# Attention on one core: query rows interleaved by halves, three value visits, the normalisation on ScalarE and GpSimd, and scores as products of 64 rows with both halves of the keys side by side

### What does this kernel compute?

```python
scores = np.matmul(q, k.transpose(0, 1, 3, 2)) / np.sqrt(64)
psi_rel = np.log1p(np.abs(pos[:, None] - pos[None, :]))
psi_i = np.log1p(np.maximum(pos[:, None], 1.0))
h = np.maximum((psi_rel / psi_i)[..., None] @ w1 + b1, 0.0)
scores = scores + (h @ w2).transpose(2, 0, 1)[None]
attn = np.exp(scores - scores.max(-1, keepdims=True))
attn = attn / (attn.sum(-1, keepdims=True) + 1e-09)
x = np.matmul(attn, v)              # 4 x 8 x 576 x 64
# tokens x (2304 x 512) -> mixture of 8 experts, top 1 -> RMS norm, SiLU-gated feed-forward
```

### What does the change do?

- Queries: high and low parts get tiles of their own (`qhi`, `qlo`), each on 128 partitions with the same 64 rows twice. A half of the keys is now three products over 64 rows (high by high, high by low, low by high); the first half uses partitions 0 to 63 and the second 64 to 127, and the two are issued one after the other.
- Mixed unit: the last 64 rows of the two heads are interleaved in blocks of 16, so that all value products have 144 columns instead of 160 or 128. Its bias comes by eight loads instead of two, and its result leaves by eight stores instead of two.
- The values are visited three times (slots 1, 2 and 4), six blocks of 32 keys each, instead of five times.
- Normalisation: ScalarE only copies the turned-back products (two copies instead of four scaled ones), VectorE's product and second reciprocal go, and GpSimd multiplies by the inverse sums and then adds the logits. Stores follow one pair later.
- Order: VectorE adds the bias of head 1 between its two transposes, ScalarE takes an exponential ahead of the copy of the output, and each transpose has its own semaphore step.

```diff
-    VISITS = (range(0, 3), range(3, 9), range(9, 12), range(12, 15), range(15, NK))
+    R = Q // 2
+    VISITS = {1: range(0, 6), 2: range(6, 12), MIX: range(12, NK)}
...
-    qs = place("a_qs", [P, 2, 2 * 640], f32r)
+    qhi = place("a_qhi", [P, 2, 2 * BLK + 2 * P], f32r)
...
+        if s == MIX:
+            parts = [(0, 2 * BLK), (1, 2 * BLK + P - R)]
+        else:
+            parts = [(h, BLK * h + P * s)]
+        ops = [(a, c, q, k) for a, c in parts for q, k in ((qhi, khi), (qhi, klo), (qlo, khi))]
+        for i, (a, c, q, k) in enumerate(ops):
+            for half in range(2):
+                rows = slice(64 * half, 64 * half + 64)
+                mm = e.matmul(s_ps[:, h, half, 0:HALF], q[rows, u, c:c + P],
+                              k[rows, u, a * S + half * HALF:a * S + (half + 1) * HALF],
                               start=(i == 0), stop=(i == len(ops) - 1))
         mm.then_inc(s_s, 1)
...
+        def store(p, u):
             e.wait_ge(s_xs, sem.at(s_xs, p + 1))
             sem.apart(e, p)
-            for t in range(2, 4):
+            for t in range(MIX):
                 e.dma_start(xd[bass.ds(wrapped(p) % B * S + P * t, P), bass.ds(wrapped(p) // B * P, P)].rearrange("p (h d) -> p h d", h=2),
-                            xp[:, u, t, :, 0:64]).then_inc(s_st1[u], 16)
+                            xp[:, u, t, :, 0:64]).then_inc(s_st[u][0], 16)
             for h in range(2):
-                e.dma_start(xd[bass.ds(wrapped(p) % B * S + BLK, 64), bass.ds(wrapped(p) // B * P + 64 * h, 64)],
-                            xp[64 * h:64 * h + 64, u, MIX, h, 0:64]).then_inc(s_st1[u], 16)
+                for g in range(NG):
+                    at = Q * g + R * h
+                    e.dma_start(xd[bass.ds(wrapped(p) % B * S + BLK + R * g, R), bass.ds(wrapped(p) // B * P + 64 * h, 64)],
+                                xp[at:at + R, u, MIX, h, 0:64]).then_inc(s_st[u][1 + h], 16)
...
+        def normal(p, u):
             e.wait_ge(s_xf, sem.at(s_xf, p + 1))
             sem.apart(e, p)
+            e.wait_ge(s_r, sem.at(s_r, p + 1))
+            sem.apart(e, p)
+            if not isinstance(p, int):
+                e.wait_ge(s_ql, sem.at(s_ql, p + 4))
+                sem.apart(e, p)
+            tiles = xp[:, u, 0:MIX, :, :].rearrange("p t h d -> p (t h) d")
+            mixed = xp[:, u, MIX, :, :].rearrange("p h d -> p (h d)")
+            e.tensor_tensor(tiles, tiles, rinv[:, u, 0:2 * MIX].unsqueeze(2).to_broadcast([P, 2 * MIX, XW]), ALU.mult)
+            e.tensor_scalar(mixed, mixed, rinv[:, u, 2 * MIX:TPP], None, ALU.mult).then_inc(s_xs, 1)
+
             e.wait_ge(s_xs, sem.at(s_xs, p + 1))
             sem.apart(e, p)
-            if not isinstance(p, int):
-                e.wait_ge(s_ql, sem.at(s_ql, p + 3))
-                sem.apart(e, p)
             part = rt.part[:, bass.ds(p % B, 1), :, :].rearrange("p b t c -> p (b t) c")
             e.tensor_tensor(part.rearrange("p t (h e) -> p t h e", h=2), part.rearrange("p t (h e) -> p t h e", h=2),
                             xp[:, u, :, :, 64:XW], ALU.add).then_inc(s_pa, 1)
...
             for u in range(2):
+                with e.If(it > 2 - u):
+                    normal(it * 2 + u - 5, 1 - u)
                 split_k(e, it, u)
                 split_q(e, it, u)
-                if u == 0:
-                    with e.If(it > 1):
-                        add_logits(it * 2 - 3, 1)
-                else:
-                    add_logits(it * 2 - 2, 0)
         e.wait_ge(s_ql, sem.at(s_ql, NPAIR - 1))
         rt.constants(e)
-        for p in range(NPAIR - 3, NPAIR):
-            add_logits(p, p % 2)
+        for p in range(NPAIR - 5, NPAIR):
+            normal(p, p % 2)
...
-                        mixed = g // 2 == h
-                        first = 0 if h == 0 else P if mixed else P + Q
-                        n, to = P + Q * mixed, 0 if h and mixed else Q
-                        mm = e.matmul(o_ps[64 * h:64 * h + 64, g, to:to + n], vv[rows, u, k, 64 * h:64 * h + 64],
-                                      pt[rows, u, k, first:first + n], start=(k == 0), stop=(k == NK - 1))
+                        to = 0 if h else R
+                        mm = e.matmul(o_ps[64 * h:64 * h + 64, g, to:to + P + R], vv[rows, u, k, 64 * h:64 * h + 64],
+                                      pt[rows, u, k, (P + R) * h:(P + R) * (h + 1)], start=(k == 0), stop=(k == NK - 1))
...
+                if s in VISITS and from_pair(p, 1):
                     values(p - 1, 1 - u, uses - 1 + u, VISITS[s])
...
         def turn(p, u, s, h):
-            unit, n, w = p * TPP + 2 * s, p * SLOTS + s, (u + s) % 2
+            unit, w = p * TPP + 2 * s + h, (u + s) % 2
             if s == 0 and h == 0:
                 e.wait_ge(s_o, sem.at(s_o, p - 1))
             at = P if s == MIX else (P + Q) * h + Q * s
-            e.wait_ge(s_e, sem.at(s_e, unit + h + 1))
-            t = e.transpose(pt[:, u, :, at:at + Q], pr[:, w, S * h:S * h + S].rearrange("p (k q) -> p k q", q=Q))
-            if h or s == MIX:
-                t.then_inc(s_t, 1)
+            e.wait_ge(s_e, sem.at(s_e, unit + 1))
+            e.transpose(pt[:, u, :, at:at + Q], pr[:, w, S * h:S * h + S].rearrange("p (k q) -> p k q", q=Q)).then_inc(s_t, 1)
         def inverse(p, u):
             e.wait_ge(s_e, sem.at(s_e, p * TPP + TPP))
-            e.reciprocal(rinv[:, u, 0:TPP], sums[:, u, :]).then_inc(s_r, 1)
-            e.reciprocal(rinv[:, u, TPP:TPP + 1], sums[:, u, TPP - 1:TPP]).then_inc(s_r, 1)
-
-        def normal(p, u, uses, back_ps):
-
-            e.wait_ge(s_r, sem.at(s_r, p * 2 + 2))
-            e.wait_ge(s_bk, sem.at(s_bk, p * 2 + 2))
-            e.wait_ge(s_st1[u], sem.at(s_st1[u], uses * 64))
-            e.wait_ge(s_pa, sem.at(s_pa, p - 1))
-            e.tensor_tensor(xp[:, u, 2:, :, :], back_ps[1][:, 0:6 * XW].rearrange("p (t h d) -> p t h d", t=3, h=2),
-                            rinv[:, u, 4:].rearrange("p (t h) -> p t h", h=2)
-                            .unsqueeze(3).to_broadcast([P, 3, 2, XW]), ALU.mult).then_inc(s_xs, 1)
+            e.wait_ge(s_xs, sem.at(s_xs, p - 1))
+            e.reciprocal(rinv[:, u, :], sums[:, u, :]).then_inc(s_r, 1)
         def pair(p, u, uses):
             for s in range(SLOTS):
@@ -674,80 +677,75 @@
                 if exists(np_):
                     add_bias(np_, nu, nuses, ns, 0)
                 turn(p, u, s, 0)
+                if exists(np_) and ns != MIX:
+                    add_bias(np_, nu, nuses, ns, 1)
                 if s != MIX:
                     turn(p, u, s, 1)
                 if s == MIX - 1 and from_pair(p, 1):
                     inverse(p - 1, 1 - u)
-                if s == MIX - 1:
-                    past_second(e, p, u, lambda: normal(p - 2, u, uses - 1, back_ps))
-                if exists(np_) and ns != MIX:
-                    add_bias(np_, nu, nuses, ns, 1)
...
-            e.wait_ge(s_t, sem.at(s_t, n - 1))
+            e.wait_ge(s_t, sem.at(s_t, p * TPP + (h - 2, 0)[s] if s < 2 else unit - 3))
...
-        def normal(p, u, uses, back_ps):
-
-            e.wait_ge(s_r, sem.at(s_r, p * 2 + 2))
+        def keep_back(p, u, uses, back_ps):
+
+            for s in s_st[u]:
+                e.wait_ge(s, sem.at(s, uses * 64))
+            e.wait_ge(s_pa, sem.at(s_pa, p - 1))
             e.wait_ge(s_bk, sem.at(s_bk, p * 2 + 1))
-            e.wait_ge(s_st0[u], sem.at(s_st0[u], uses * 32))
-            e.wait_ge(s_pa, sem.at(s_pa, p - 1))
-            for t in range(2):
-                for h in range(2):
-                    n = 2 * t + h
-                    x = e.activation(xp[:, u, t, h, :], back_ps[0][:, XW * n:XW * n + XW], ACT.Copy, scale=rinv[:, u, n:n + 1])
-            x.then_inc(s_xf, 1)
+            e.activation(xp[:, u, 0:2, :, :].rearrange("p t h d -> p (t h d)"), back_ps[0][:, 0:4 * XW], ACT.Copy)
+            e.wait_ge(s_bk, sem.at(s_bk, p * 2 + 2))
+            e.activation(xp[:, u, 2:, :, :].rearrange("p t h d -> p (t h d)"), back_ps[1][:, 0:6 * XW], ACT.Copy).then_inc(s_xf, 1)
...
+                if exists(np_):
+                    exps(np_, nu, nuses, ns, 0)
                 if s == MIX and from_pair(p, 1):
                     keep_out(p - 1, ot)
-                if exists(np_):
-                    exps(np_, nu, nuses, ns, 0)
                 if exists(np_) and ns != MIX:
                     exps(np_, nu, nuses, ns, 1)
                 if s == MIX - 1:
-                    past_second(e, p, u, lambda: normal(p - 2, u, uses - 1, back_ps))
+                    past_second(e, p, u, lambda: keep_back(p - 2, u, uses - 1, back_ps))
```

More of the change, by code:

```diff
@@ L298, in front_stages @@
     place = arena.run(arena.XPAR)
-    qraw = place("a_qraw", [P, 2, 2, S])
+    qraw = place("a_qraw", [P, 2, 2 * S])
     sums = place("a_sums", [P, 2, TPP])
-    rinv = place("a_rinv", [P, 2, TPP + 1])
+    rinv = place("a_rinv", [P, 2, TPP])
     nmax = place("a_nmax", [P, 2])
@@ L312, in front_stages @@
```

(127 more changed lines are left out.)

41 lines of the change are left out of this document (15 added, 26 removed).

### What does the profiler show before the change?

The page is one execution under the profiler, slowest core; times in us unless marked ns, Lnnn a source line. Parts: engine busy times, 40 slices in busy tenths (PEclk is TensorE's granted clock), DMA queues, the critical chain, the costliest instruction groups (busy, mean ns, idle before and its releaser), DMA issues.

```text
span 1016.5 us, 27755 instructions
## 1 busy us (share of the span) xinstructions
PE 983.2 (97%) x10129; PEld 856.9 (84%) x10130; DVE 773.8 (76%) x1197; ACT 419.4 (41%) x830; POOL 201.6 (20%) x192
## 2 busy tenths in 40 slices
PE   6888999999999999999999999999999999999997
PEld 2357888888888999999999999888888888888996
DVE  8998999999958378574664799786777787767674
ACT  7975666666636365353532433211221122112211
POOL 1035665555404112221210000010010001000101
PEclk9979999999999999999999999999999999999999
DMA  4883867677327656234221800030110001000100
GB/s 152 304 298 147 282 204 285 189 250 252 117 55 263 229 179 219 96 116 157 72 76 57 288 2 1 1 97 1 42 41 0 0 31 42 1 1 1 42 1 32
DMA packets 66560, 117.46 MB, mean 116 GB/s; under 512 B 27120, under 2 KB 36384, under 8 KB 64464
## 3 DMA queue, kind: packets, MB, share of 16 engines
q1 hardware_dynamic: 62480, 103.45, 30.0%
q0 software_dynamic: 4032, 13.37, 3.8%
HBM read 91.41 MB, written 25.40 MB: 115 GB/s over the span
## 4 chain that ended last, share of the span: by engine, by line
PE 88%; issue 1%; DVE 1%; ACT 1%; DMA 0%; POOL 0%; DVEq 0%; POOLq 0%; ACTq 0%
PE psum L1831 29%; PE psum L1839 14%; PE psum L1316 11%; PE psum L1325 11%; PE psum L593 9%; PE psum L465 9%; PE psum L607 2%; PE psum L1302 1%; PE psum L909 1%; DVE f_eg L1784 0%; ACT a_pr L701 0%; PE psum L1365 0%; DMA e_xin<-x_tokens,r_idx 0%; ACT a_ot L728 0%; PE psum L929 0%
## 5 line engine op out<-in xcount | busy, mean ns | idle before, releaser
L1784 DVE RECIPROCAL f_eg<-f_eg 128x512 f32<-128x512 f32 (+1 forms) x60 | 181.5, 3026 | 0.0
L1750 ACT ACTIVATE f_eg<-psum 128x512 f32<-128x512 f32 (+1 forms) x60 | 33.4, 556 | 317.0 <-PE psum L1831 317.0
L1831 PE MATMUL psum<-f_x,f_ghi 128*128 128x384 f32 (+2 forms) x480 | 138.1, 368 | 0.4 <-DVE f_x L1643 0.4
L1831 PE MATMUL psum<-f_x,f_vhi 128*128 128x384 f32 (+2 forms) x480 | 137.4, 367 | 0.0
L701 ACT ACTIVATE a_pr<-a_sc,a_nmax 128x576 f32<-128x576 f32 x144 | 110.9, 771 | 62.1 <-DVE a_nmax L640 61.8
L640 DVE CUSTOM_DVE_ANT_0 a_sc<-psum,a_bias 128x576 f32<-128x576 f32 x144 | 103.9, 743 | 13.9 <-issue 5.6
L1717 POOL DMA_INDIRECT out<-f_ob,f_cols x18 | 17.7, 985 | 458.2 <-ACT f_ob L1734 319.0
L465 PE MATMUL psum<-a_khi,a_qs 128*128 128x288 f32 x320 | 100.1, 333 | 5.1 <-DVE a_nmax L640 4.2
L593 PE MATMUL psum<-a_pt,a_v 32*64 32x128 f32 (+1 forms) x4608 | 100.3, 294 | 4.4 <-issue 3.0
L651 DVE STREAM_TRANSPOSE a_pt<-a_pr 128x576 f32<-128x576 f32 x144 | 104.1, 757 | 0.0
L1831 PEld LDWEIGHTS psum<-f_x,f_ghi 128*128 128x128 f32 x480 | 89.2, 188 | 13.6 <-DVE f_x L1643 0.6
(11 more groups left out here) (245 smaller groups left out, 2097.9 us busy)
## 6 DMA issues: line engine op xcount, KB each, us to landing
a_v<-v SPq DMA_DIRECT2D x16, 1152.0 KB, 5.6
e_raw<-ew SPq DMA_DIRECT2D x16, 1024.0 KB, 5.4
bias_ihj<-b_res SPq DMA_DIRECT2D x36, 288.0 KB, 2.8
a_bias<-bias_ihj SPq DMA_DIRECT2D x16, 576.0 KB, 6.5
a_qraw<-q SPq DMA_DIRECT2D x15, 576.0 KB, 4.4
a_kraw<-k SPq DMA_DIRECT2D x15, 576.0 KB, 5.4
xn_t<-e_yn SPq DMA_DIRECT2D x8, 576.0 KB, 3.1
x_tokens<-a_xp SPq DMA_DIRECT2D x64, 64.0 KB, 3.7
```

The costliest lines, as they stand in the source:

```text
L1750: e.activation(self.eg[:, k % 2, 0:w], self.g_ps[k % 2][:, 0:w], ACT.Exp, scale=-1.0).then_inc(self.s_e, 1)
L1784: e.reciprocal(x, x).then_inc(self.s_c, 1)
L1831: mm = e.matmul(acc[:, 0:width], a, b, start=(q == 0 and i == 0), stop=(q == KD - 1 and i == 2))
```

### How long did it take before?

| | |
|---|---|
| time, median of 3 runs | 1019.81 us (1019.11 to 1019.92) |
| span of the profiled execution, its own time from first to last instruction | 1016.5 us |
| mean granted TensorE clock | 0.994 |
| busy over the span: TensorE, VectorE, ScalarE, GpSimd | 983.2, 773.8, 419.4, 201.6 us |
| busy from 150 to 250 us, in attention: TensorE | 99.1 us |
| VectorE | 94.7 us |
| ScalarE | 66.6 us |
| GpSimd | 58.0 us |

### What happened to the run time?

Run time went up by 2.4%.

The changed kernel takes 1045.2 us (median of 4 runs, 1043.8 to 1046.1) against 1019.9: a ratio of 1.0242, 95% interval 1.0227 to 1.0257, so 2.4% slower. The span of the profiled execution is 1042.8 us instead of 1016.5, the mean granted TensorE clock 0.974 instead of 0.994.

A forecast was written before the change was run, and what follows sets the result against it. The prediction took VectorE to become the bound of an attention pair, 12.9 us instead of 13.84: 14 us saved over about 15 pairs, less 2 us at start and end, 12 us less, so 1008 us, between 997 and 1020.

The forecast's parts named there:

- 64-row products of the two halves run side by side: Attention scores on TensorE: 60 products of 64 rows fill 30 slots at 0.156 us, 4.7 us a pair instead of 6.25.
- VectorE becomes the bound, with a pair of 12.9 us instead of 13.84: Attention pairs: VectorE keeps 12.1 us plus a reciprocal, TensorE needs 11.6; 0.95 us saved for about 15 pairs, 14 us.
- The end and "more small loads at the start" cost 2 us: Start and end of attention: GpSimd's last two products, the second pair's copies and more small loads give 2 us back.
- The end: Last two pairs: GpSimd multiplies some 650 elements, 1.5 us each, against 0.61 us on VectorE; part of the 2 us back.
- Slower only if the products queue: Scores on TensorE: queued 64-row float32r products take 9.4 us, TensorE 16.3 us a pair, kernel near 1057 us; slower, chance 0.18.

### Why was the prediction wrong?

The main cause: the change filled SyncE's queue. It interleaves the mixed unit's rows in blocks of 16, so that the result of a pair leaves by 12 stores instead of 6, and the mixed unit's bias, loaded for every new two heads, comes by 8 loads instead of 2; and it puts the stores, which now wait for GpSimd's product, ahead of the bias loads. An issue takes about 0.5 us on SyncE (12 stores 6.7 us, 8 loads 4.1), and SyncE issues in the program's order. In the three pairs with new bias loads VectorE, and TensorE with it, stood still for up to 6 us, and the granted clock fell to one half after it (a visit to the values 2.75 to 3.18 instead of 1.78 us): these pairs took 18.4, 21.5 and 19.2 us instead of 13.7. With three of the bias loads (slots 1 to 3) issued ahead of the stores the kernel took 1035.3 us instead of 1045.2; with as few stores and bias loads as before and the order left 1026.3; with both 1020.2. The two together account for 25.0 of the 25.3 us lost against before. The kernels with fewer transfers leave out the interleaving of the mixed rows in the stores and the bias, so these rows of the output are wrong; from the first product of the experts to the end they take 697.5 and 697.7 us, where the changed kernel takes 697.6. How the loss splits between number and order is open: before the change the values and the mixed unit's bias stood ahead of the stores too, and no run put the whole old order back with all the new issues.

The Trainium skill's page "DMA: Bandwidth & Descriptors" says, in its section on transfers issued from GpSimd (Anatomy of one DMA), that any wait for a semaphore happens on the issuing sequencer, before dispatch. The trace of the changed kernel agrees, for SyncE: nine times, 36.7 us in all, SyncE waited for GpSimd's product ahead of the stores, and in three of the pairs bias loads stood behind them.

Point by point:

- *64-row products of the two halves run side by side.* Right. Two of them start every 0.13 us, as one product of 128 rows did; with both halves on the same partitions they took 0.26 us, and the kernel 41.7 us more. The Trainium skill's page "TensorEngine Tiling (Array Packing)" (Key Properties) says that tiles operate independently; the trace agrees, with the 0.13 us. The reading that led there was off: it took 74 products for a visit of six blocks, which has 96, and 0.156 us for a score product, which starts 0.13 us after the last.
- *VectorE becomes the bound, with a pair of 12.9 us instead of 13.84.* The mechanism was right, the size was off: undisturbed pairs took 13.1 to 13.5 us. 18 bias additions and transposes at 0.67 us and a reciprocal are 12.3 us, as forecast, but VectorE also waits about 0.7 us for scores behind a visit of six blocks, once or twice a pair, and 0.2 us here and there. The gain was 0.5 us a pair, not 0.95.
- *The end and "more small loads at the start" cost 2 us.* This is the step that failed: the 2 us stood for the slower end and all the new transfers, and the transfers with their order cost 25.0 us (1045.2 against 1020.2). They were counted as a few loads at the start; they stand in every pair (6 more stores) and once more in every fourth (6 more loads), on an engine whose queue the prediction did not add up. In a pair with new bias loads the issues went from about 15 (4 loads of values, keys, queries and the first bias, 3 of bias, 6 stores, 2 of mixed bias) to 27, some 13 us at 0.5 us, a whole pair. That the stores would wait for GpSimd's product, ahead of those loads, was not weighed at all.
- *The end.* From the one but last way back (the product that turns a pair's result back to rows by token) to the first expert product the changed kernel lost 9.9 us: 3.7 in the last values, 2.6 where GpSimd multiplies two pairs one after the other instead of VectorE (2 us forecast for it and the start; a pair's product took 1.79 us, not 1.5, as it has 720 columns and not some 650), and 3.7 up to the experts. There the queue acts again: 24 stores were issued from 314.03 to 326.3, and the first expert's weights, which VectorE had named at 323.1, were issued at 328.91; before, they were named at 299.2 and issued at 302.02. In the three kernels with few stores this last loss was 0.4 to 1.1 us.
- *Slower only if the products queue.* This was named as the strongest way to a slower time, near 1057 us, but it was not the way it came out slower; the way taken was not among those weighed.

What is left without the queue: the kernel with few transfers and the three bias loads first, at 1020.2 us, gains 6.2 us in 13 pairs (13.43 us each instead of 13.91) and gives 2.2 back before the first way back and 6.6 between the one but last way back and the experts. So even undisturbed the change would have been worth nothing measurable in this place (1.0012 [1.0, 1.0024]). Of the 6.6 us, 2.9 are the last pair's values, 2.6 GpSimd's products and 1.1 the way to the experts. Of the 2.9 us, 2.5 lie in two gaps of TensorE, 1.40 and 1.46 us, where before one of 0.41 us is seen; it waits in them for nothing that the profile shows, and their cause is open. What costs 2.2 us at the start was not isolated either (the granted clock from 60 to 100 us was 0.74, before the change 0.87).

### What carries over to other kernels?

Before a layout is changed, count the transfers that it makes on each issuing engine in the densest period, at the issue time that the trace shows, and compare the sum with the period: bytes say nothing of it (here the kernel with the same bytes in six fewer stores a pair took 12.3 us less). Where one queue serves loads and stores in order, a store that waits for a late result belongs behind the loads that others will need first (here 10 us for three of the loads), and the move of a step to a later engine moves that store. A gain in a steady pair must be read beside the start and the end, where the new step has nothing to hide behind.

### What did the runs show of the hardware that was not expected?

- A transfer of 4 KB holds SyncE almost as long as one of 64 KB: the eight stores of 16 rows took 4.11 us to issue, the four of 128 rows 2.30 us, 0.51 and 0.58 us each.
- GpSimd took 643 ns for a product of 128x144 with a scalar for each partition, 1151 ns for one of 128x576 with a broadcast operand, and 2656 ns for a subtraction of 128x1152.
- In the last pair's values TensorE stood twice for 1.74 us in the changed kernel (chain of waits below: start us, us, what), where before the change one gap of 0.41 us is seen; the kernel at 1020.2 us has them too (the second fence, TensorE's timeline with the idle time in brackets; the third is the kernel before). Their cause is open.

```profile
301.13 2.59 PE psum L609 x138
303.72 1.74 issue
305.45 2.27 PE psum L609 x128
307.72 1.74 issue
309.46 0.71 PE psum L609 x22
```

```profile
284.64 2.27 PE L605 MATMUL psum<-a_pt,a_v 32*64 32x144 f32 x128 [1.40 <-issue]
288.37 0.71 PE L605 MATMUL psum<-a_pt,a_v 32*64 32x144 f32 x22 [1.46 <-issue]
```

```profile
288.57 1.59 PE L593 MATMUL psum<-a_pt,a_v 32*64 32x128 f32 x72 [0.41 <-issue]
```
